# Second layer's tiles turned in 32 by 32 blocks by VectorE, their blocks put in place by DMAs

**Trace summary.** How to read it: one execution, slowest core, us unless ns; L and a number is a source line. 1 busy time by engine, 2 the same in 40 slices (tenths; PEclk the granted TensorE clock), 3 DMA queues, 4 the chain that set the end, 5 groups by cost and what they waited for, 6 DMA issues and landing times.

```text
span 624.4 us, 8550 instructions
## 1 busy us (share of the span) xinstructions
PE 605.4 (97%) x3064; PEld 512.1 (82%) x3064; DVE 273.9 (44%) x698; ACT 237.0 (38%) x525; POOL 232.5 (37%) x241
## 2 busy tenths in 40 slices
PE   3999899999999999998999999999999999999997
PEld 3888788888888888887888887878888888888886
DVE  3489367556668676643330114671131212221112
ACT  2677556545554645543454445411121011110110
POOL 7555357454656564454667775400000000000000
PEclk9999999999999999999999999999999999999999
DMA  6544343353333332223455554000000100010001
GB/s 135 135 117 93 87 112 101 90 147 83 104 85 101 85 87 76 88 73 84 152 143 144 138 148 135 17 1 0 2 1 0 68 0 0 0 68 0 1 0 68
DMA packets 81591, 46.40 MB, mean 74 GB/s; under 512 B 39952, under 2 KB 72208, under 8 KB 81552
## 3 DMA queue, kind: packets, MB, share of 16 engines
q1 hardware_dynamic: 81264, 45.89, 26.9%
q10 hardware_dynamic: 288, 0.00, 0.0%
HBM read 42.73 MB, written 3.15 MB: 73 GB/s over the span
## 4 chain that ended last, share of the span: by engine, by line
PE 89%; DVE 5%; issue 2%; ACT 2%; DMA 1%; POOL 1%; ACTq 0%; DVEq 0%
PE ps L586 27%; PE ps L588 27%; PE ps L587 27%; PE ps L676 5%; DVE probs L1176 1%; PE ps L796 1%; PE ps L596 1%; PE ps L654 1%; DMA limits<-in_n_local 1%; PE ps L608 1%; ACT probs L932 1%; PE ps L602 1%; POOL w_lo_a L516 1%; DVE qT_lo L1202 1%; DMA stage<-in_moe_w_ch 0%
## 5 line engine op out<-in xcount | busy, mean ns | idle before, releaser
L516 POOL TENSOR_TENSOR w_lo_a<-stage,w_hi_a 128x512 fp32r<-128x512 f32 x94 | 122.2, 1321 | 24.5 <-ACT w_hi_a L898 23.7
L586 PE MATMUL ps<-xT_hi,w_hi_a 128*128 128x512 f32 (+1 forms) x240 | 93.9, 391 | 2.8 <-DVE hT_lo L1271 1.7
L586 PE MATMUL ps<-w_hi_a,hT_hi 128*128 128x512 f32 x232 | 93.7, 404 | 0.0
L588 PE MATMUL ps<-xT_hi,w_lo_a 128*128 128x512 f32 (+1 forms) x240 | 93.6, 390 | 0.0
L587 PE MATMUL ps<-xT_lo,w_hi_a 128*128 128x512 f32 (+1 forms) x240 | 93.4, 389 | 0.0
L588 PE MATMUL ps<-w_hi_a,hT_lo 128*128 128x512 f32 x232 | 90.8, 392 | 0.0
L587 PE MATMUL ps<-w_lo_a,hT_hi 128*128 128x512 f32 x232 | 90.5, 390 | 0.0
L1374 DVE SCALAR_TENSOR_TENSOR hT_lo<-ps,hT_hi 128x512 fp32r<-128x512 f32 x36 | 24.9, 692 | 149.4 <-ACT hT_hi L1041 149.4
L1041 ACT ACTIVATE hT_hi<-ps 128x512 fp32r<-128x512 f32 x36 | 21.5, 598 | 170.2 <-PE ps L588 170.2
L1194 DVE STREAM_TRANSPOSE probsT<-probs 32x256 f32<-32x256 f32 (+1 forms) x212 | 70.5, 333 | 4.1 <-ACT probs L932 1.2
L522 POOL TENSOR_TENSOR hT_lo<-h_full,hT_hi 128x512 fp32r<-128x512 f32 x29 | 37.5, 1294 | 92.0 <-ACT hT_hi L973 92.0
(11 more groups left out here) (108 smaller groups left out, 996.5 us busy)
## 6 DMA issues: line engine op xcount, KB each, us to landing
stage<-in_moe_w_ch SPq DMA_DIRECT2D x120, 256.0 KB, 2.9
q_raw<-in_q SPq DMA_DIRECT2D x12, 256.0 KB, 3.5
k_raw<-in_k SPq DMA_DIRECT2D x12, 256.0 KB, 3.6
vt<-in_v SPq DMA_DIRECT2D x12, 256.0 KB, 3.2
out<-x SPq DMA_DIRECT2D x12, 256.0 KB, 2.2
stage<-in_moe_w_tok SPq DMA_DIRECT2D x6, 256.0 KB, 2.8
gain<-in_moe_g_ln SPq DMA_DIRECT2D x1, 256.0 KB, 5.1
limits<-in_n_global ACTq DMA_DIRECT2D x1, 1.0 KB, 3.3
```

Source lines behind the costliest of these rows:

```text
L516: nc.gpsimd.tensor_tensor(w_lo(u), stage[:, u % 3, :], w_hi(u).bitcast(F32), ALU.subtract).then_inc(split, 1)
L586: pe.matmul(dst, a_hi, b_hi, start=first, stop=False)
L588: return pe.matmul(dst, a_lo, b_hi, start=False, stop=last)
```

**Old kernel.**

| what | before |
|---|---|
| median of 3 runs | 626.53 us |
| profiled execution, its own time | 626.31 us |
| its span | 624.4 us |
| TensorE busy | 605.4 us (97%), 3064 matmuls |
| VectorE busy | 273.9 us (44%), 698 instructions |
| ScalarE busy | 237.0 us (38%), 525 instructions |
| TensorE's share of the chain that ended last | 89% |
| DMA queue q1 | 81264 packets, 45.89 MB, 26.9% of 16 engines |

**Computes.**

```python
a = softmax(scale * q @ k.T + bias)           # B=2, H=8, S=768, D=64, masked
x = (a @ v) with heads side by side           # (2, 768, 512)
xn = (x - mean) / sqrt(var + 1e-6) * g_ln
x = x + relu(xn @ w_ch1) @ w_ch2              # first layer, hidden 2048
h = relu(x.T @ w_tok1) @ w_tok2               # token mix, hidden 256
u = x + h.T
out = u + relu(u @ moe2_w_ch1) @ moe2_w_ch2   # second layer, hidden 1536
```

**Modification.** VectorE copies a tile into xc and transposes it there in blocks of 32 by 32, in place. SyncE, once all weights are split, issues 16 DMAs for a tile; each moves four blocks (32 partitions by 4 by 32 numbers) from xc to their rows in stage, a buffer that the weights no longer use. Two buffers of xc and two of stage take turns. ScalarE and VectorE write the halves from stage. TensorE no longer turns these 12 tiles. Ahead of the second layer VectorE copies tiles 0 to 3 behind additions 1, 2, 5 and 6, and writes their low halves behind additions 5, 6, 9 and 10.

```diff
@@ sync engine, behind the loads of the weights
+            def place(n):
+                sp.wait_ge(layers[1].xc_ready, n + 1)
+                if n >= 2:
+                    sp.wait_ge(layers[1].xT_lo_ready, n - 1)
+                j = n % CT
+                to = turned(j).rearrange("p (a c) -> p a c", a=KC)
+                of = blocked(j).rearrange("p (a b c) -> p a b c", a=KC, b=P // GLOB)
+                for i in range(P // GLOB):
+                    for b in range(P // GLOB):
+                        sp.dma_start(to[b * GLOB:(b + 1) * GLOB, :, i * GLOB:(i + 1) * GLOB],
+                                     of[i * GLOB:(i + 1) * GLOB, :, b, :]).then_inc(placed[n % 2], 16)
+
+            sp.wait_ge(split, len(units))
+            for n in range(CT):
+                place(n)
             for t in range(TT):
+                if t % CT == 0:
+                    for n in range(t + CT, min(t + 2 * CT, TT)):
+                        place(n)
 
                 sp.wait_ge(layers[1].u_ready, CT + t + 1)
                 sp.dma_start(out_v[t], x[:, t, :]).then_inc(stored, 16)
@@ tensor engine
-            def turn_xc(L, n0, j):
-                pe.wait_ge(L.xc_ready, n0 + (j + 1))
-                if j >= 2:
-                    pe.wait_ge(L.xT_lo_ready, n0 + (j - 1))
-                for a in range(KC):
-                    mm = pe.transpose(ps[:, X_BANK + j % 2, a * P:(a + 1) * P], xc[:, j % 2, a * P:(a + 1) * P],
-                                      ident[:])
-                mm.then_inc(L.xc_turned, 1)
-                    if ahead and nf - 6 <= f < nf - 2:
-                        turn_xc(L, c * CT + CT, f - (nf - 6))
-                if 0 <= n - TURN < CT:
-                    turn_xc(two, 0, n - TURN)
@@ scalar engine
-            def turned_hi(L, n0, j, par):
-                act.wait_ge(L.xc_turned, n0 + (j + 1))
-                nc.scalar.copy(xt_tile(xT_hi, par, j), ps[:, X_BANK + j % 2, :].rearrange("p (a c) -> p a c", a=KC)
+            def turned_hi(L, n0, pairs0, j, par):
+                act.wait_ge(placed[j % 2], (pairs0 + (j // 2 + 1)) * PLACED)
+                nc.scalar.copy(xt_tile(xT_hi, par, j), turned(j).rearrange("p (a c) -> p a c", a=KC)
@@ vector engine
-            def feed(L, n0, j):
+            def feed(L, n0, pairs0, j):
                 if j >= 2:
-                    dve.wait_ge(L.xc_turned, n0 + (j - 1))
-                V.tensor_copy(xc[:, j % 2, :], x_tile(n0 + j)).then_inc(L.xc_ready, 1)
+                    dve.wait_ge(placed[j % 2], (pairs0 + j // 2) * PLACED)
+                V.tensor_copy(blocked(j), x_tile(n0 + j)).then_inc(fed, 1)
+                dve.wait_ge(fed, n0 + (j + 1))
+                V.transpose(blocked(j), blocked(j)).then_inc(L.xc_ready, 1)
 
             def turned_lo(L, n0, j, par):
                 dve.wait_ge(L.xT_hi_ready, n0 + (j + 1))
-                V.tensor_tensor(xt_tile(xT_lo, par, j), ps[:, X_BANK + j % 2, :].rearrange("p (a c) -> p a c", a=KC),
+                V.tensor_tensor(xt_tile(xT_lo, par, j), turned(j).rearrange("p (a c) -> p a c", a=KC),
                                 xt_tile(xT_hi, par, j).bitcast(F32), ALU.subtract).then_inc(L.xT_lo_ready, 1)
@@ vector engine, adding the token mix ahead of the second layer
-                if n == TURN - 1:
-                    dve.wait_ge(u_mixed, CT)
-                    feed(two, 0, 0)
-                    feed(two, 0, 1)
-                elif 0 <= n - TURN < CT:
-                    j = n - TURN
-                    if j + 2 < CT:
-                        feed(two, 0, j + 2)
-                    turned_lo(two, 0, j, 1)
+                for j in range(CT):
+                    if n == (1, 2, CT + 1, CT + 2)[j]:
+                        dve.wait_ge(u_mixed, j + 1)
+                        feed(two, 0, 0, j)
+                    if n == (CT + 1, CT + 2, 2 * CT + 1, 2 * CT + 2)[j]:
+                        turned_lo(two, 0, j, 1)
```

More of the change, by code:

```diff
@@ L57, in build @@
     FAR = MASKED / slopes[-1]
-    TURN = TT - CT - 1
+    PLACED = 16 * (P // GLOB) ** 2
     assert C == UNIT and W == 2 * P and TT % CT == 0 and NF1 == CT * PAIRS and UNITS_TOK + UNITS2 <= RING + EXTRA
@@ L281, in build @@
         last_done = sem("last_done")
+        fed = sem("fed")
+        placed = [sem(f"placed{i}") for i in range(2)]
         stored = sem("stored")
@@ L315, in other, with blocked, turned @@
             return par * -1 + 1
+        def blocked(j):
+            return xc[:, j % 2, :]
+        def turned(j):
+            return stage[:, j % 2, :]
         def xt(t, par, a):
@@ L1043, in mlp_chunk @@
                     if ahead and L.nf - 6 <= f < L.nf - 2:
-                        turned_hi(L, c * CT + CT, f - (L.nf - 6), other(par))
+                        turned_hi(L, c * CT + CT, c * 2 + 2, f - (L.nf - 6), other(par))
             def mlp(L):
                 for j in range(CT):
-                    turned_hi(L, 0, j, 1)
+                    turned_hi(L, 0, 0, j, 1)
                 with act.Fori(0, NCH - 1) as c:
@@ L1379, in mlp_chunk @@
                         if 0 <= j < CT:
-                            feed(L, c * CT + CT, j)
+                            feed(L, c * CT + CT, c * 2 + 2, j)
                         if 1 <= j < CT + 1:
```

**Forecast.** Behind the attention the kernel was taken as bound by TensorE. Adding the late entry and subtracting eight turns gave 626.5 + 15.5 - 3.5 = 638.5 us; predicted 638 us, between 627 and 651.

**After the run.** The kernel now needs 10.1% more time.

| | before | after |
|---|---|---|
| median | 626.56 us (4 runs) | 690.16 us (689.33 to 691.79, 4 runs) |
| profiled execution, its own time / span | 626.31 / 624.4 us | 691.79 / 690.0 us |
| TensorE busy, matmuls | 605.4 us, 3064 | 618.1 us, 3016 |
| packets of queue q1 | 81264 | 108912 |

The kernel became 63.6 us slower: ratio 1.1015, 95% interval 1.1 to 1.103. The profiled execution is the longest of the four after. Its page, in four parts: busy time, the slices with the granted clock, the chain that ended last, and a DMA issue.

The account below looks back on a forecast made before the run.

Parts of the forecast that it names:

- Slower, and at the entry of the second layer: Ahead of the second layer, four tiles occupy SyncE until about 433.3 us, so TensorE starts some 15.5 us late; slower: 0.88.
- An issue at 0.4 us: On SyncE's queue, each of a tile's 16 DMAs costs 0.4 us to issue, 6.4 us a tile.
- The same sum: SyncE's queue at the second layer's entry: 407.7 + 4 x 6.4 = 433.3 us; landing and halves bring 437.
- Inside a chunk this hides: In the chunks, hidden blocks every 5.8 us cover the tiles; a late half delays TensorE only after several us.
- 5.3 us for the turns taken off TensorE: In TensorE's chain, 12 turns of 0.44 us go, 5.3 us; the eight not at the entry give back 3.5 us.
- The strongest way to the other side: Small-DMA issue far below 0.37 us, tile lands in 4 to 5, entry hides: 621.5 us; faster had chance 0.08.

**Why the prediction had the direction and missed the size.**

The main cause of 690.2 us instead of 626.6: SyncE's queue. 192 issues of 0.60 us, one every 0.645, give 10.3 us a tile, and every tile that TensorE needs comes at that pace. With the same packets in four DMAs a tile instead of 16 the kernel took 627.3 us instead of 690.2; with a quarter of the packets in 16 DMAs it still took 686.6.

- **Slower, and at the entry of the second layer: right.** The forecast was that four tiles through one queue and two buffers would outlast the additions of the token mix. They did.
- **An issue at 0.4 us: the step that failed.** The forecast counted 0.4 us, from a load's 0.37 us on SyncE, called the smallest there (the stores' 0.33 are smaller), and 0.45 us for one on ScalarE, and so 6.4 us a tile. These copies took 0.60 us each and 0.645 from start to start: 10.3 us a tile. Rows of the kernel before, a few lines on in SyncE's timeline (start, duration), had a load's issue at a higher price:

```profile
33.19 0.37 SPq L357 DMA_DIRECT2D q_raw<-in_q  x1
33.60 0.58 SPq L400 DMA_DIRECT2D stage<-in_moe_w_ch  x1
```

  The second one follows the first at once and takes 0.58 us, for 256 KB. Taken as the price, it would have brought the forecast near the measured one, but partly by luck, for it is not the burst that makes these copies dear. After a rest of 34 us of the queue, the first copy of the next series costs as much (start, duration):

```profile
485.81 0.58 SPq L469 DMA_DIRECT2D stage<-xc  x1
```

  With four DMAs a tile, six copies that came 2.8 us behind the one before took 0.59 us each. Loads of 256 KB after a rest took 0.37 us (median), and the stores of the result, 256 KB each, 0.33. So what was wrong was to carry a load's price over to copies inside the core. Bytes don't explain the difference: a copy of 4 KB after a rest still took 0.51 us. What does is open; no run here separates it.

  The same sum with 10.3 us a tile has the last issue end at 407.7 + 4 x 10.3 = 448.9 us, and a first matmul at some 452.4 instead of 437; it came at 454.09. In the trace the first issue began at 408.37 us, and one of the first tile's took 1.78.
- **"Inside a chunk this hides": wrong, by the same term.** The forecast set 6.4 us a tile against 5.8 a block, which leaves little. 5.8 is near the pace of blocks with a turn in them (5.9 before the change); without turns it is 5.44, so 6.4 us a tile would by the same reckoning have cost some 4 x (6.4 - 5.44) = 4 us a chunk, an estimate. 10.3 us against 5.44 is nearly 5 us for each of four tiles, since ScalarE and VectorE take tiles and hidden blocks in one order and each late tile holds up the next block. With the DMAs in the chunks alone the kernel took 656.65 us: 15.7 and 14.6 us more in two chunks that the forecast had as free. That is less than 4 x 5, in part because the turns taken off TensorE gave some 1.8 us a chunk back. With half of the issues on GpSimd's queue, about 5 us a tile, the chunks did hide it.
- **5.3 us for the turns taken off TensorE: supported for the eight in the chunks.** The forecast gave these eight 3.5 us; with four DMAs a tile the two chunks were 3.7 us shorter than before. At the entry the gain of the other four is not seen, since it lies inside the delay.
- **"The strongest way to the other side", a small DMA whose issue costs far less than 0.37 us: did not occur.** Its time, 621.5 us, is also 0.3 us off its own terms (626.5 - 5.3 = 621.2). 4 KB, 16 KB and 64 KB cost 0.59, 0.60 and 0.64 us to issue (medians).
- **The granted clock had no term.** In the waits TensorE stood at its lower level for a good part (0.60 granted from 412 to 454 us), and the layer's first block took 1.8 us longer than before. With four DMAs a tile, where the tiles came only 2.5 us late, the first block cost another 2.5 us at a granted clock of 0.50. What slow matmuls between two late tiles and behind them cost in the chunks was not tried by itself.

The Trainium skill, Perfetto Trace Analysis, section "What 'DMA-bound' means", describes the picture: a kernel can be bound by the DMA sequencer, seen as an issuing engine's track that is solid with DMA slices. This trace agrees, with 64 issues in 42.94 us. That section of the Trainium skill names large descriptors as what matters. No run here made them larger; with pieces of 128 bytes throughout, a quarter of them in as many DMAs took away 3.5 us, and as many of them in a quarter of the DMAs 63 us, so the measurement decides for the count of DMAs. Of DMAs issued from several engines the Trainium skill, DMA: Bandwidth & Descriptors, section "Issuing engines are not separate DMA queues", says that they save only the sequencer's time to initiate them, usually small relative to the DMA itself. Here one issue (0.60 us) is smaller than its landing (1.8 us), but landings overlap and issues don't: that time set the pace, and a second queue was worth 54 us.

The ledger of the 65.6 us between the two profiled spans: 33.8 at the entry, 16.2 and 14.9 in the two chunks that make tiles ready for the next, 0.8 ahead of them.

**What to carry to other kernels.**

Count DMAs, not bytes, when a change replaces an engine's work by copies: take the price of an issue, multiply by the number for a tile, and compare with the time that the consumer needs for a tile (5.44 us here). The price has to come from the same kind of transfer: here a load issued after a rest took 0.37 us, a store 0.33, and a copy inside the core 0.58 even after a rest, 0.645 from start to start in a series. Where no row has that kind, the range has to take in the dearer rows as well, such as the 0.58 us of a load that follows another at once. If the product is larger, every tile loses the difference, wherever it is placed; if it is smaller, as with four DMAs or two queues, the chunks hide it, and only a stretch with too little work to lie behind, the entry here, still pays, with its wait and with a slower clock behind the wait. TensorE turned a tile in 0.44 us of its time: a replacement has to hide completely to win that.

**What the runs showed of the hardware that was not expected.**

SyncE's issue of a copy inside the core hardly depends on how much it moves: 0.591 us for 32 packets, 0.601 for 128, 0.639 for 512 (medians). It does depend on the kind of transfer: loads and stores of 256 KB that found the queue at rest took 0.37 and 0.33 us to issue. GpSimd's issues took 0.548 us each, and both queues ran side by side. While 24 GB/s and 16% of the DMA engines' time were in use, the copies still held up TensorE.
